# Width dispatch as one if/else nest and a dense stage without block borders, in a float32 attention, MoE and MLP kernel

## The diff under test

The eight tests of the width class become one nest of if and else that asks for the classes in the order 4, 3, 5, 2, 6, 1, 7, 0. The dense stage is written out as 48 steps without a loop, on each engine; the up product of step g+2 is issued before the down product of step g also where g+2 belongs to the next block. The copies of a finished block's accumulators move behind the second step of the next block, and GpSimd's scatters are written out too.

```diff
@@ -38,9 +38,12 @@
 STEPS2 = F2 // PART
 WIDE = 256
 NARROW = (176, 192, 200, 208, 216, 224, 240)
+WIDTH_ORDER = (4, 3, 5, 2, 6, 1, 7, 0)
 BLOCK = 512
 BLOCKS = TOKENS // BLOCK
 PASSES = 16
+DENSE = BLOCKS * STEPS2
+EARLY = 2
 RING = 8
 AHEAD = 4
 LO_AHEAD = 3
...
@@ -528,27 +535,23 @@
                     nc.scalar.copy(acc_cross[:, c, :], acc_ps[:, c, WIDE:2 * WIDE]).then_inc(mid_hi_done, 1)
 
             base = STEPS1 * n_pass
-            with act.Fori(0, BLOCKS) as b:
-                step = base + STEPS2 * b
-                for f in range(STEPS2):
-                    act.wait_ge(up_done, step + f + 1)
-                    nc.scalar.activation(act_out[:, f % 2, :], up_ps[:, f % 2, :], ACT.Sigmoid
-                                         ).then_inc(sig_done, 1)
-
-                    def next_piece():
-                        split_hi(f + AHEAD, 16 * n_pass + 32 * b + 16 * ((f + AHEAD) // RING + 1))
-
-                    if f + AHEAD < STEPS2:
-                        next_piece()
-                    else:
-                        with act.If(b < BLOCKS - 1):
-                            next_piece()
-                    act.wait_ge(silu_done, STEPS2 * b + f + 1)
-                    nc.scalar.copy(h_two[:, f % HBUF, 0, :], act_out[:, f % 2, :]).then_inc(h_hi_done, 1)
+
+            def copy_out(b):
                 act.wait_ge(out_free, 16 + 64 * b)
                 for j in range(2):
                     act.wait_ge(acc_full, 3 * b + j + 1)
                     nc.scalar.copy(out_sb[:, j, :], acc_ps[:, j, :]).then_inc(out_done, 1)
+
+            for g in range(DENSE):
+                act.wait_ge(up_done, base + g + 1)
+                nc.scalar.activation(act_out[:, g % 2, :], up_ps[:, g % 2, :], ACT.Sigmoid).then_inc(sig_done, 1)
+                if g + AHEAD < DENSE:
+                    split_hi(g + AHEAD, 16 * n_pass + 32 * (g // STEPS2) + 16 * ((g % STEPS2 + AHEAD) // RING + 1))
+                act.wait_ge(silu_done, g + 1)
+                nc.scalar.copy(h_two[:, g % HBUF, 0, :], act_out[:, g % 2, :]).then_inc(h_hi_done, 1)
+                if g >= STEPS2 and g % STEPS2 == EARLY - 1:
+                    copy_out(g // STEPS2 - 1)
+            copy_out(BLOCKS - 1)
 
         @block.vector
         def _(dve):
...
@@ -737,27 +740,28 @@
 
             dve.sem_inc(out_done, 4)
             base = STEPS1 * n_pass
-            with dve.Fori(0, BLOCKS) as b:
-                step = base + STEPS2 * b
-                for f in range(STEPS2):
-                    dve.wait_ge(sig_done, STEPS2 * b + f + 1)
-                    nc.vector.tensor_tensor(act_out[:, f % 2, :], up_ps[:, f % 2, :], act_out[:, f % 2, :], ALU.mult
-                                            ).then_inc(silu_done, 1)
-                    if f + LO_AHEAD < STEPS2:
-                        split_lo(f + LO_AHEAD, step + f + LO_AHEAD + 1)
-                    else:
-                        with dve.If(b < BLOCKS - 1):
-                            split_lo(f + LO_AHEAD, step + f + LO_AHEAD + 1)
-                    dve.wait_ge(h_hi_done, step + f + 1)
-                    nc.vector.tensor_tensor(h_two[:, f % HBUF, 1, :], act_out[:, f % 2, :],
-                                            h_two[:, f % HBUF, 0, :].bitcast(F32), ALU.subtract).then_inc(h_lo_done, 1)
+
+            def copy_out(b):
                 dve.wait_ge(out_done, 4 * b + 6)
                 for j in range(2, 4):
                     if j == 2:
                         dve.wait_ge(acc_full, 3 * b + 3)
                     else:
-                        dve.wait_ge(down_done, step + STEPS2)
+                        dve.wait_ge(down_done, base + STEPS2 * (b + 1))
                     nc.vector.tensor_copy(out_sb[:, j, :], acc_ps[:, j, :]).then_inc(out_done, 1)
+
+            for g in range(DENSE):
+                dve.wait_ge(sig_done, g + 1)
+                nc.vector.tensor_tensor(act_out[:, g % 2, :], up_ps[:, g % 2, :], act_out[:, g % 2, :], ALU.mult
+                                        ).then_inc(silu_done, 1)
+                if g + LO_AHEAD < DENSE:
+                    split_lo(g + LO_AHEAD, base + g + LO_AHEAD + 1)
+                dve.wait_ge(h_hi_done, base + g + 1)
+                nc.vector.tensor_tensor(h_two[:, g % HBUF, 1, :], act_out[:, g % 2, :],
+                                        h_two[:, g % HBUF, 0, :].bitcast(F32), ALU.subtract).then_inc(h_lo_done, 1)
+                if g >= STEPS2 and g % STEPS2 == EARLY - 1:
+                    copy_out(g // STEPS2 - 1)
+            copy_out(BLOCKS - 1)
 
         @block.tensor
         def _(pe):
...
@@ -925,50 +929,60 @@
                     down(STEPS1 - 1, [c])
 
 
-            for n, width in enumerate(NARROW + (WIDE,)):
+            def passes_of(width):
+                transpose_rows(0)
+                with pe.Fori(0, n_pass) as p:
+                    run_pass(p, width)
+
+            def by_width(classes):
+
+                n = classes[0]
                 with pe.If(w_class == n):
-                    transpose_rows(0)
-                    with pe.Fori(0, n_pass) as p:
-                        run_pass(p, width)
+                    passes_of((NARROW + (WIDE,))[n])
+                with pe.Else():
+                    if len(classes) > 2:
+                        by_width(classes[1:])
+                    else:
+                        passes_of((NARROW + (WIDE,))[classes[1]])
+
+            by_width(WIDTH_ORDER)
 
             base = STEPS1 * n_pass
-            with pe.Fori(0, BLOCKS) as b:
-                step = base + STEPS2 * b
-
-                def up2(f):
-                    pe.wait_ge(lo_done, step + f + 1)
-
-                    if f == 0:
-                        pe.wait_ge(mid_done, 2 * n_pass)
-                    if f == 2:
-                        pe.wait_ge(mid_done, 2 * n_pass + 2)
-                    if f >= 2:
-                        pe.wait_ge(h_lo_done, step + f - 1)
-                    for c in range(DC):
-                        cs = slice(PART * c, PART * (c + 1))
-                        last = product(up_ps[:, f % 2, :], w_hi[:, f % RING, 0, cs], w_lo[:, f % RING, 0, cs],
-                                       mid_hi[:, c, bass.ds(BLOCK * b, BLOCK)], mid_lo[:, c, bass.ds(BLOCK * b, BLOCK)],
-                                       c == 0, c == DC - 1)
-                    last.then_inc(up_done, 1)
-
-                def down2(f):
-                    pe.wait_ge(h_lo_done, step + f + 1)
-                    if f == 0:
-                        pe.wait_ge(out_done, 4 * b + 4)
-                    for j in range(BLOCK // PART):
-                        ts = slice(PART * j, PART * (j + 1))
-                        last = product(acc_ps[:, j, :], h_two[:, f % HBUF, 0, ts], h_two[:, f % HBUF, 1, ts],
-                                       w_hi[:, f % RING, 1, :], w_lo[:, f % RING, 1, :], f == 0, f == STEPS2 - 1)
-                        if f == STEPS2 - 1 and j < BLOCK // PART - 1:
-                            last.then_inc(acc_full, 1)
-                    last.then_inc(down_done, 1)
-
-                for f in range(STEPS2):
-                    up2(f)
-                    if f >= 2:
-                        down2(f - 2)
-                down2(STEPS2 - 2)
-                down2(STEPS2 - 1)
+
+            def up2(g):
+                pe.wait_ge(lo_done, base + g + 1)
+                if g == 0:
+                    pe.wait_ge(mid_done, 2 * n_pass)
+                if g == EARLY:
+                    pe.wait_ge(mid_done, 2 * n_pass + 2)
+                if g >= 2:
+                    pe.wait_ge(h_lo_done, base + g - 1)
+                ns = slice(BLOCK * (g // STEPS2), BLOCK * (g // STEPS2 + 1))
+                for c in range(DC):
+                    cs = slice(PART * c, PART * (c + 1))
+                    last = product(up_ps[:, g % 2, :], w_hi[:, g % RING, 0, cs], w_lo[:, g % RING, 0, cs],
+                                   mid_hi[:, c, ns], mid_lo[:, c, ns], c == 0, c == DC - 1)
+                last.then_inc(up_done, 1)
+
+            def down2(g):
+                b, f = g // STEPS2, g % STEPS2
+                pe.wait_ge(h_lo_done, base + g + 1)
+                if f == 0:
+                    pe.wait_ge(out_done, 4 * b + 4)
+                for j in range(BLOCK // PART):
+                    ts = slice(PART * j, PART * (j + 1))
+                    last = product(acc_ps[:, j, :], h_two[:, g % HBUF, 0, ts], h_two[:, g % HBUF, 1, ts],
+                                   w_hi[:, g % RING, 1, :], w_lo[:, g % RING, 1, :], f == 0, f == STEPS2 - 1)
+                    if f == STEPS2 - 1 and j < BLOCK // PART - 1:
+                        last.then_inc(acc_full, 1)
+                last.then_inc(down_done, 1)
+
+            for g in range(EARLY):
+                up2(g)
+            for g in range(DENSE):
+                if g + EARLY < DENSE:
+                    up2(g + EARLY)
+                down2(g)
 
 
```

(57 more changed lines are left out.)

## The computation

```python
for t in range(S):
    state = gamma[None, :, None, None] * state + np.einsum('bhd,bhe->bhde', k[:, :, t], v[:, :, t])
    y[:, :, t] = scale * np.einsum('bhd,bhde->bhe', q[:, :, t], state)
...
# experts: x (1536, 512), w1 (8, 512, 1024), w2 (8, 1024, 512); disp holds each expert's rows
h = np.maximum(np.einsum('ecd,edf->ecf', disp, w1), 0.0)
y = np.einsum('ecf,efd->ecd', h, w2)
out[i] = gate_w[i] * y[expert_idx[i], pos[i]]
...
# dense: w_in (512, 2048), w_out (2048, 512)
h = x @ w_in
g = h * (1.0 / (1.0 + np.exp(-h)))
return (g @ w_out).astype(np.float32)
```

## Where the time went without the edit

| what | value |
| --- | --- |
| time, median of 3 | 591.07 us |
| the profiled execution's own time, and its span | 590.01 us, 587.8 us |
| TensorE (PE) busy | 533.6 us, 91% of the span |
| VectorE, ScalarE, GpSimd busy | 305.0, 259.4, 97.5 us |
| 0 to 98 us (attention): PE busy, granted clock | 89.92 us, 1.00 |
| 98 to 128.58 us (sorting, before the first pass) | 3.42 us, 0.51 |
| 128.58 to 306 us (expert passes) | 176.02 us, 0.98 |
| 306 to 313.1 us (before the dense stage) | 0.17 us, 0.80 |
| 313.1 to 577.5 us (dense stage, three blocks) | 87.37, 87.48 and 87.98 us; clock 0.98, 1.00, 1.00 |
| 577.5 to 587.8 us (last copies and stores) | 1.24 us, 0.78 |

### Profiler output for the unedited kernel

The page is one execution under the profiler, slowest core; times in us unless marked ns, Lnnn a source line. Parts: engine busy times, 40 slices in busy tenths (PEclk is TensorE's granted clock), DMA queues, the critical chain, the costliest instruction groups (busy, mean ns, idle before and its releaser), DMA issues.

```text
span 587.8 us, 9392 instructions
## 1 busy us (share of the span) xinstructions
PE 533.6 (91%) x3312; PEld 480.5 (82%) x3312; DVE 305.0 (52%) x590; ACT 259.4 (44%) x457; POOL 97.5 (17%) x95
## 2 busy tenths in 40 slices
PE   4999998019999999999986999999999999999993
PEld 4999997019999999999985888887888887888882
DVE  1355565506778767867862534444534444444421
ACT  1344553105656756756662433444433444443320
POOL 3122221201303303303317100002000002000002
PEclk9999998558999999999997999999999999999998
DMA  9768861107485476476461741233232233210001
GB/s 192 136 178 216 217 161 37 61 7 249 143 306 190 143 293 214 148 263 238 158 234 7 140 143 72 74 141 117 98 143 71 75 139 124 95 66 0 0 0 71
DMA packets 53772, 78.80 MB, mean 134 GB/s; under 512 B 43255, under 2 KB 43255, under 8 KB 46576
## 3 DMA queue, kind: packets, MB, share of 16 engines
q1 hardware_dynamic: 49680, 71.32, 38.7%
q0 software_dynamic: 3248, 6.79, 3.3%
q10 hardware_dynamic: 816, 0.29, 0.2%
HBM read 73.18 MB, written 6.35 MB: 135 GB/s over the span
## 4 chain that ended last, share of the span: by engine, by line
PE 89%; issue 4%; DMA 3%; DVE 2%; ACT 1%; POOL 1%; POOLq 0%; SPq 0%; DVEq 0%; ACTq 0%
PE up_ps L873 12%; PE up_ps L874 12%; PE up_ps L875 12%; PE acc_ps L880 9%; PE acc_ps L873 7%; PE acc_ps L874 7%; PE acc_ps L875 7%; PE acc_ps L881 4%; PE y_ps L809 4%; PE sc_ps L780 4%; PE qk_ps L771 2%; PE st_ps L798 2%; PE tp_ps L867 2%; PE y_ps L792 2%; PE rt_ps L830 1%
## 5 line engine op out<-in xcount | busy, mean ns | idle before, releaser
L622 DVE TENSOR_TENSOR w_lo<-stage,w_hi 128x1024 fp32r<-128x1024 f32 x112 | 142.5, 1279 | 0.0
L465 ACT CAST w_hi<-stage 128x1024 fp32r<-128x1024 f32 x112 | 115.9, 1042 | 0.0
L744 DVE TENSOR_TENSOR act_out<-up_ps,act_out 128x512 f32<-128x512 f32 x48 | 33.2, 692 | 138.4 <-ACT act_out L535 138.4
L535 ACT ACTIVATE act_out<-up_ps 128x512 f32<-128x512 f32 x48 | 28.7, 598 | 152.3 <-PE up_ps L875 152.3
L873 PE MATMUL up_ps<-mid_hi,w_lo 128*128 x192 | 75.8, 395 | 8.5 <-issue 6.9
L880 PE MATMUL acc_ps<-h_two,w_hi 128*128 128x432 f32 x256 | 82.4, 374 | 0.0
L874 PE MATMUL up_ps<-mid_lo,w_hi 128*128 x192 | 75.4, 393 | 0.0
L875 PE MATMUL up_ps<-mid_hi,w_hi 128*128 x192 | 75.4, 393 | 0.0
L873 PE MATMUL acc_ps<-w_hi,h_two 128*128 128x512 f32 x192 | 74.7, 389 | 0.0
L874 PE MATMUL acc_ps<-w_lo,h_two 128*128 128x512 f32 x192 | 74.7, 389 | 0.0
L875 PE MATMUL acc_ps<-w_hi,h_two 128*128 128x512 f32 x192 | 74.7, 389 | 0.0
(11 more groups left out here) (120 smaller groups left out, 781.3 us busy)
## 6 DMA issues: line engine op xcount, KB each, us to landing
stage<-experts SPq DMA_DIRECT2D x32, 1024.0 KB, 5.5
stage<-dense SPq DMA_DIRECT2D x24, 1024.0 KB, 4.8
q_in<-q SPq DMA_DIRECT2D x12, 256.0 KB, 5.0
k_in<-k SPq DMA_DIRECT2D x12, 256.0 KB, 5.3
v_in<-v SPq DMA_DIRECT2D x12, 256.0 KB, 5.3
token_rows<-x_wt SPq DMA_DIRECT2D x12, 256.0 KB, 4.6
rows<-token_rows,pick POOLq DMA_INDIRECT x18, 5.1
ct<-consts ACTq DMA_DIRECT2D x1, 264.5 KB, 4.0
```

The lines of the kernel that those rows point to most:

```text
L465: nc.scalar.copy(w_hi[:, ring, :, :], src).then_inc(hi_done, 1)
L535: nc.scalar.activation(act_out[:, f % 2, :], up_ps[:, f % 2, :], ACT.Sigmoid).then_inc(sig_done, 1)
L622: nc.vector.tensor_tensor(w_lo[:, ring, :, :], src, w_hi[:, ring, :, :].bitcast(F32), ALU.subtract).then_inc(lo_done, 1)
L744: nc.vector.tensor_tensor(act_out[:, f % 2, :], up_ps[:, f % 2, :], act_out[:, f % 2, :], ALU.mult).then_inc(silu_done, 1)
```

## Forecast, written ahead of the run

TensorE, busy 91% of the span, sets the end, so only its idle can be won: entry 9.3 + exit 4.7 + clock 1 + borders 1 = 16 us, so 575 us, range 571 to 585.

## On the chip

The kernel now needs 3.6% less time.

The changed kernel took 570.46 us (median of 4 runs, 569.05 to 574.28) against 591.93 us for the kernel before beside it (median of 4 runs, 591.0 to 594.05). The ratio is 0.9643, with a 95% interval of 0.9585 to 0.9701: faster by 3.6%. The profiled execution took 569.05 us, with a span of 567.2 us (590.01 and 587.8 before).

A forecast was written before the change was run, and what follows sets the result against it.

The forecast's parts named there:

- the entry to the expert passes: Ahead of the first transposes: class 4 tested first falls into its body, saving four jumps, 9.3 us of 11.03 us issue.
- the exit: Between last pass product and first dense product: three jumps become one, 7.0 less 2.3, saving 4.7 us.
- the clock: Start of the dense stage: less idle before it shortens the slow-clock start, perhaps 1 us.
- the block borders: Dense stage: two of three waits for first hidden halves go when the up product runs across the border, 1 us.
- The size of a taken branch: Jumps over pass bodies: near 2.3 us each, from 7.0 us over three at the exit; four near 9.3 us.
- The accumulator copies: At dense block borders: four copies end about 0.4 us before they are wanted, so they cost little.
- The fear that longer straight code would make TensorE wait for instructions: Part of the slower case, with entry issue staying and borders stalling for the copies: 595 us; slower given 0.02.

## Looking back

### Why the prediction named the right places and too small a sum

**The main cause was foreseen.** The kernel went from 591.93 to 570.46 us mainly because TensorE no longer jumps over the code bodies of widths that it does not use. With the if/else nest alone the kernel took 573.11 us against 591.53, 18.4 us less; with the written-out dense stage alone 590.91 us, a difference that its interval does not tell from none. The forecast was 575 us with a range of 571 to 585, and the time lies 0.5 us below that range, less than the 5 us over which the four runs scatter. The direction and the places were right; the sum of 16 us was too small. The two profiled executions differ by 20.6 us: the entry to the expert passes brought 2.0 us more than forecast, the exit 0.4, the clock 0.8, the block borders 0.6, and 0.8 lies in attention, where nothing was forecast.

**The size of a taken branch was the step that failed.** The prediction divided the 7.0 us of idle at the exit by three jumps and took 2.3 us for each. The sequencer's records show why that is too low. At the exit the sequencer ran ahead of the matmuls: it met the first test at 303.7, while TensorE had queued work until 306.2, so 2.5 us of the branches were hidden, and the three take 8.7 us in sum. The first of them took only 0.34 us, with no instruction transfer in it. The branches with transfers took 3.0 to 5.1 us. The four at the entry took 14.36 us, not 9.3.

**The entry brought 11.3 us where 9.3 were forecast.** Once class 4 was tested first, the test took 0.09 us and the first transposes waited for the gathered rows, as forecast. The rows bound the gain: the body was reached at 112.6 us and the first gathered half let TensorE start at 115.85, so 3.3 us of the 14.3 us of branches removed turned into waiting for data, and about 11.0 were left to gain. The profile of the kernel before had that number already: 11.03 us of issue between the landing of the rows and the transposes. The prediction saw it and took the count of jumps instead; with 11.0 in the sum it would have said about 573 us. With the nest alone the same stretch shrank by 11.0 us. With the nest in the old order the kernel took 581.41 us, with 15.1 us of branches at the entry again.

**The exit was sized nearly right by luck: two errors cancel.** 4.7 us were forecast, three jumps less one, and 5.1 measured (6.93 to 1.81 us of idle). The one branch left costs 4.04 us, not 2.3, but it began at 291.6 while TensorE had queued work until 294.1, so 2.5 us of it are hidden. With the new order but flat tests, which has seven branches there, TensorE stood idle for 30.8 us and the kernel took 603.85 us: the else, and not the order, is what cures the exit.

**The clock was worth 1.8 us, not 1.** The prediction expected the shorter gap before the dense stage to shorten its start at the low clock. Before, the granted clock was 0.80 in the 7.1 us gap and 0.50 from 313.1 to 316.9 us, the lower of the two levels, and the first dense up product took 4.86 us to the sigmoid that follows; after a gap of 1.8 us at 1.00 it took 3.06 us. The page "TensorE: Matmul & The Clock Gate" of the Trainium skill, section "What's actually happening", gives the two levels as 1.2 and 2.4 GHz; the trace agrees, as successive matmuls start 0.43 us apart at 0.50 and 0.23 us apart at full clock.

**The border waits were worth 1.6 us, not 1.** Before, TensorE waited at the start of each of the three blocks for the first hidden half; with the up product issued across the border two of the three waits are gone. The prediction counted the 0.52 us of idle of each. But across such a wait the starts of two matmuls lie 0.91 us apart instead of 0.23, and the next two 0.30, so a stop costs 0.75 us. From the third up product to the last matmul the stage took 257.18 us before and 255.55 after.

**The accumulator copies cost nothing, as forecast.** The four copies of a finished block now run while the next block is under way, and they end 0.9 us ahead of the down product that needs the space; 0.4 was the estimate. The fear that longer straight code would make TensorE wait for instructions did not come true: between 300 and 557 us the changed kernel shows 9 transfers on the instruction queue q8, the one that the branches used, where the loop had 3 (320 to 577 us), and no wait for issue.

**The rest is scatter.** The last 0.8 us of the difference between the profiled executions lies in attention, which the change does not touch.

### What to carry to other kernels

A runtime choice among large unrolled bodies is paid for in taken branches, each 3 to 7.6 us here when instructions were transferred in it, and 0.1 us when the test falls through. Test the likely class first, and end the chosen body with an else nest, or the cost comes back at the exit. Before dividing an idle stretch by a count of jumps, look at the sequencer's own branch records: part of them may be hidden behind queued work. And where the chain shows how long an engine stood idle after its data had landed, take that as the gain: here it was 11.03 us, and 11.3 came.

### What the runs showed that was not expected

- Branches that jump over bodies which differ only in width cost very differently: 0.34 to 0.35 us with no instruction transfer, 3.0 to 3.7 us (once 5.67) with one, and 4.7 to 7.6 us with two. The one branch that leaves the nest took 4.0 to 4.2 us with one transfer, in three kernels. Why a transfer was slower in the exit with seven branches was not tried. Nor was it tried why the first branch behind the loop of passes needed no transfer.
- The unchanged attention stage varies between executions by 5 us: the copy x_wt at its end began at 98.09 us in the changed kernel, where the granted clock was 1.00 throughout, and at 103.21 us with the dense stage alone, where it was 0.89 from 15 to 30 us and 0.84 from 50 to 70 us, with TensorE busy all the time in both. The clock missing there, 0.11 of 15 us and 0.16 of 20 us, makes 4.9 of the 5.1 us; why it was lowered is open. The 13 runs of the kernel before scatter from 588.45 us (mean granted clock 0.961) to 595.27 us (0.951), which fits; which stretch of them ran slowly was not looked at.
